# Third score tiles beside the first two, whole hidden tiles per pair, and part of the w_in split on ScalarE

**Trace summary.** One profiled execution on the slowest core, in us unless ns is written; L12 is line 12 of the kernel. 1 busy time (PEld: TensorE's weight loads), 2 busy tenths in 40 slices (PEclk: granted clock), 3 DMA queues, 4 the chain that ended last, 5 costly groups with the idle time before them and its releaser, 6 DMA issues.

```text
span 623.8 us, 8172 instructions
## 1 busy us (share of the span) xinstructions
PE 617.9 (99%) x3206; PEld 480.8 (77%) x3206; DVE 331.4 (53%) x565; ACT 258.3 (41%) x272; POOL 46.0 (7%) x46
## 2 busy tenths in 40 slices
PE   8999999999999999999999999999999999999998
PEld 4335666777777777777779999999988888888998
DVE  5986999998677677677663332222411121111221
ACT  7985455656555555555413322222411121111220
POOL 0115724700000000000000000000000000000000
PEclk9999999999999999999999999999999999999999
DMA  8432245342222222221014111222522234111501
GB/s 293 139 118 61 87 155 158 107 132 92 73 92 87 76 88 91 71 92 58 29 60 145 62 51 55 73 73 80 172 78 59 68 106 130 48 38 31 171 2 64
DMA packets 31863, 57.17 MB, mean 92 GB/s; under 512 B 3536, under 2 KB 18000, under 8 KB 31824
## 3 DMA queue, kind: packets, MB, share of 16 engines
q1 hardware_dynamic: 31824, 56.64, 28.0%
HBM read 40.11 MB, written 16.52 MB: 91 GB/s over the span
## 4 chain that ended last, share of the span: by engine, by line
PE 96%; ACT 2%; DVE 1%; issue 1%; DVEq 0%; ACTq 0%
PE banks L480 13%; PE banks L482 13%; PE banks L481 13%; PE banks L493 12%; PE banks L492 12%; PE banks L494 12%; PE banks L438 8%; PE banks L393 5%; PE banks L352 3%; PE banks L450 2%; PE banks L418 1%; ACT e L636 1%; PE banks L461 1%; PE banks L509 0%; ACT e L623 0%
## 5 line engine op out<-in xcount | busy, mean ns | idle before, releaser
L480 PE MATMUL banks<-x_hi,w_hi 128*128 128x448 f32 x384 | 142.9, 372 | 0.0
L482 PE MATMUL banks<-x_hi,w_lo 128*128 128x448 f32 x384 | 140.7, 366 | 0.0
L481 PE MATMUL banks<-x_lo,w_hi 128*128 128x448 f32 x384 | 140.6, 366 | 0.0
L493 PE MATMUL banks<-x_lo,w_hi 128*128 128x512 f32 (+2 forms) x384 | 139.4, 363 | 0.0
L494 PE MATMUL banks<-x_hi,w_lo 128*128 128x512 f32 (+2 forms) x384 | 139.4, 363 | 0.0
L492 PE MATMUL banks<-x_hi,w_hi 128*128 128x512 f32 (+2 forms) x384 | 139.4, 363 | 0.0
L821 DVE SCALAR_TENSOR_TENSOR x_lo<-e,beside,x_hi 128x512 fp32r<-128x512 f32 (+1 forms) x48 | 32.5, 684 | 115.4 <-ACT x_hi L650 115.4
L480 PEld LDWEIGHTS banks<-x_hi,w_hi 128*128 128x128 f32 x384 | 72.1, 188 | 15.0 <-issue 8.3
L650 ACT ACTIVATE x_hi<-e,beside 128x512 fp32r<-128x512 f32 (+1 forms) x48 | 31.7, 669 | 116.7 <-PE banks L494 116.7
L492 PEld LDWEIGHTS banks<-x_hi,w_hi 128*128 128x128 f32 x384 | 72.1, 188 | 9.0
L493 PEld LDWEIGHTS banks<-x_lo,w_hi 128*128 128x128 f32 x384 | 72.1, 188 | 8.9
(11 more groups left out here) (67 smaller groups left out, 551.3 us busy)
## 6 DMA issues: line engine op xcount, KB each, us to landing
hidden_scratch<-hidden_sb SPq DMA_DIRECT2D x48, 224.0 KB, 1.9
beside<-q_k SPq DMA_DIRECT2D x23, 448.0 KB, 3.9
e<-hidden_scratch SPq DMA_DIRECT2D x32, 256.0 KB, 2.7
e<-w_out SPq DMA_DIRECT2D x16, 384.0 KB, 3.0
work<-w_in SPq DMA_DIRECT2D x22, 256.0 KB, 5.5
v_sb<-v SPq DMA_DIRECT2D x24, 192.0 KB, 2.5
y_t<-beside SPq DMA_DIRECT2D x10, 256.0 KB, 2.1
e<-hidden_scratch SPq DMA_DIRECT2D x16, 160.0 KB, 2.2
```

What stands on the lines that cost most here:

```text
L480: nc.tensor.matmul(out, w_hi[:, j, w], x_hi[:, batch % 2, c, :], start=c == 0, stop=False)
L481: nc.tensor.matmul(out, w_hi[:, j, w], x_lo[:, batch % 2, c, :], start=False, stop=False)
L482: last = nc.tensor.matmul(out, w_lo[:, j, w], x_hi[:, batch % 2, c, :], start=False, stop=c == CT - 1)
L493: nc.tensor.matmul(out, w_hi[:, j, w], ring(x_lo, n), start=False, stop=False)
```

**Old kernel.**

| what | value |
|---|---|
| median of three runs | 625.81 us |
| the profiled execution: its own time | 625.56 us |
| the profiled execution: span | 623.8 us |
| TensorE matmul busy (PE) | 617.9 us, 99% |
| TensorE weight load busy (PEld, overlaps PE) | 480.8 us, 77% |
| VectorE busy (DVE) | 331.4 us, 53% |
| ScalarE busy (ACT) | 258.3 us, 41% |
| GpSimd busy (POOL) | 46.0 us, 7% |
| granted TensorE clock | full in all of 40 slices |

**Computes.**

```python
def _attn_ref(q, k, v, cap):
    scale = 1.0 / np.sqrt(q.shape[-1])
    scores = scale * np.matmul(q, k.transpose(0, 1, 3, 2))
    scores = cap * np.tanh(scores / cap)
    scores = scores - np.max(scores, axis=-1, keepdims=True)
    attn = np.exp(scores)
    attn = attn / (np.sum(attn, axis=-1, keepdims=True) + 1e-09)
    return np.matmul(attn, v).astype(np.float32)

def _moe_ref(x, w_in, w_out, s, b):      # x: (1792, 768)
    h = x @ w_in                         # w_in: (768, 2048)
    r = np.maximum(h, 0.0)
    g = s * (r * r) + b
    return (g @ w_out).astype(np.float32)
```

**Change tried.** The third score tile of pairs 7 to 23 is computed right behind the first two, into the two hidden banks, before the value product of the pair ahead; ScalarE reads it behind the first two with a tanh of its own, and the tail has a third tanh. Each pair has a whole number of hidden tiles beside it (2 or 3) in place of 16 chunks. The high halves of the last 18 pieces of w_in are made by ScalarE, two by two, and GpSimd makes the low halves alone; the loads of those pieces stand between stores of hidden tiles. In the reciprocals of the sums three copies become one-element reductions, and the reciprocal is taken at the four places where its result is wanted, in place of one reciprocal and four copies.

```diff
--- before.py
+++ after.py
@@ -33,10 +33,12 @@
 PIECE = 512
 JPP = PIECE // P
 PIECES = CT * FF // PIECE
-CHUNKS = JT * CT
-SHARE = CHUNKS // PAIRS
-
-EARLY = 2 * CT
+
+EARLY = 2
+
+FIRST_ENDS = (4, 6, 9, 11, 13, 16)
+ENDS = (3, 5, 8, 11, 13, 16)
+assert len(ENDS) == len(FIRST_ENDS) == PAIRS and ENDS[-1] == FIRST_ENDS[-1] == JT
 
 CONSTS = 8
 
@@ -90,7 +92,7 @@
         turned = sb("turned", [P, S], F32)
         parts = sb("parts", [P, 2 * BLOCKS], F32)
         quads = sb("quads", [BLOCK, P // BLOCK, 2 * BLOCKS], F32)
-        totals = sb("totals", [BLOCK, 2, 2 * BLOCKS], F32)
+        totals = sb("totals", [BLOCK, 2 * BLOCKS], F32)
         r_sum = sb("r_sum", [P, 2, S], F32)
         xt = sb("xt", [P, S], F32)
         recips = sb("recips", [P, 2, BLOCKS], F32)
...
@@ -194,16 +197,19 @@
 
             return p + 2
 
-        def chunks_of(batch, c):
-
-            if batch == 0:
-                share = (CHUNKS - EARLY) // PAIRS
-                return EARLY + share * c, EARLY + share * (c + 1)
-            return SHARE * c, SHARE * (c + 1)
-
-        def tiles_in(first, last):
-
-            return [j for j in range(JT) if first <= CT * j + CT - 1 < last]
+        def tails_group(p):
+
+            return (p - PAIRS) // 2
+
+        def tiles_beside(batch, c):
+
+            ends = FIRST_ENDS if batch == 0 else ENDS
+            first = EARLY if batch == 0 else 0
+            return range(ends[c - 1] if c else first, ends[c])
+
+        def first_tiles(batch):
+
+            return [tiles_beside(batch, c).start for c in range(PAIRS) if (batch + 1) * PAIRS + c + 1 < ALL] if batch < B - 1 else []
 
         def hidden_tile(n):
 
@@ -220,6 +226,11 @@
             place = w_in_place(piece)
             raw = work[:, place, :] if place < 4 else first_raw[:, place - 4, :]
             return raw
+
+        def pieces_beside(p):
+
+            first = CT + 4 + 4 * (p - PAIRS)
+            return range(first, min(first + 4, PIECES))
 
         def w_in_of(tensor, piece):
             f, c = divmod(piece, CT)
@@ -309,14 +320,18 @@
                     load_v(p + 2)
                 if p + 3 < ALL:
                     load_qk(p + 3)
-                if batch == 1 and c < 4:
-                    for piece in range(10 + 4 * c, min(14 + 4 * c, PIECES)):
+                if p == PAIRS:
+                    for piece in pieces_beside(p):
                         load_w_in(piece)
                 if p == PAIRS:
-                    for j in tiles_in(0, EARLY):
+                    for j in range(EARLY):
                         store_hidden(j)
-                for j in tiles_in(*chunks_of(batch - 1, c)):
+                for j in tiles_beside(batch - 1, c):
                     store_hidden((batch - 1) * JT + j)
+
+                    nth = 2 * (j - tiles_beside(batch - 1, c).start)
+                    for piece in pieces_beside(p + 1)[nth:nth + 2]:
+                        load_w_in(piece)
 
             for j in range(JT):
                 if j == 0:
@@ -352,6 +367,19 @@
                 return nc.tensor.matmul(banks[:, bank, 0:S], qk[rows, i, 1, t * P:(t + 1) * P], qk[rows, i, 0, :],
                                         start=True, stop=True)
 
+            def free_scores(p):
+
+                pe.wait_ge(first_read, first_group(p - 1))
+                if p == PAIRS + 1:
+                    pe.wait_ge(last_read, last_group(PAIRS))
+                elif p % 2:
+                    pe.wait_ge(tails_read, tails_group(p - 1))
+
+            def free_hidden(p):
+
+                batch, c = divmod(p - 1, PAIRS)
+                pe.wait_ge(relu_done, (batch - 1) * JT + tiles_beside(batch - 1, c).start)
+
             def first_scores(p):
                 if p == 0:
                     pe.wait_ge(lead_in, 16)
@@ -360,7 +388,7 @@
                     last.then_inc(first_done, 1)
                 pe.wait_ge(qk_in[p % QK_SLOTS], qk_loads(p))
 
-                if p > 0:
+                if 0 < p <= PAIRS:
                     pe.wait_ge(first_read, first_group(p - 1))
                 if p <= PAIRS:
                     for head in range(2 if p else 0):
@@ -370,7 +398,7 @@
                     for head in range(2):
                         last = row_scores(p, head, 1, 2 + head)
                 else:
-                    pe.wait_ge(last_read, last_group(p - 1))
+                    free_scores(p)
                     for t in range(FULL - 1):
                         for head in range(2):
                             last = row_scores(p, head, t, 2 * t + head)
@@ -470,6 +497,9 @@
                 if n == 0 and c == 0:
 
                     pe.wait_ge(last_read, last_group(PAIRS - 1))
+                if c == 0 and j in first_tiles(batch):
+
+                    pe.wait_ge(last_read, last_group((batch + 1) * PAIRS + first_tiles(batch).index(j) + 1))
                 if batch == 0 and c == 0 and j % JPP == 0:
                     pe.wait_ge(w_in_hi, CT * (j // JPP + 1))
                     pe.wait_ge(w_in_lo, CT * (j // JPP + 1))
@@ -539,24 +569,24 @@
             for p in range(PAIRS, ALL):
                 batch, c = divmod(p, PAIRS)
 
+
                 if p + 1 < SPLIT:
                     first_scores(p + 1)
+                    free_hidden(p + 1)
+                    last_scores(p + 1, G1)
                 elif p + 1 < ALL:
                     first_split_scores(p + 1)
+                    free_hidden(p + 1)
+                    last_split_scores(p + 1, G1)
                 values(p)
                 if p % 2:
                     tail_values(p - 1, 2)
-                if p + 1 < ALL:
-                    pe.wait_ge(first_read, first_group(p + 1))
-                    if p % 2:
-                        tail_scores((p + 1) // 2, 0)
-                    bank = 2 if p % 2 else 0
-                    if p + 1 < SPLIT:
-                        last_scores(p + 1, bank)
-                    else:
-                        last_split_scores(p + 1, bank)
-                for chunk in range(*chunks_of(batch - 1, c)):
-                    hidden_chunk(batch - 1, chunk)
+                    if p + 1 < ALL:
+                        pe.wait_ge(first_read, first_group(p + 1))
+                        tail_scores((p + 1) // 2, 2)
+                for j in tiles_beside(batch - 1, c):
+                    for c_in in range(CT):
+                        hidden_chunk(batch - 1, CT * j + c_in)
 
             for j in range(JT + 2):
                 if j < JT:
@@ -604,6 +634,12 @@
 
             def last_tanh(p):
                 act.wait_ge(last_done, p + 1)
+                if p > PAIRS:
+
+                    tile = tile_of(p, FULL - 1, 0)
+                    nc.scalar.activation(e[:, tile:tile + 2, :], hid[:, :, 0:S], ACT.Tanh, scale=tanh_scale
+                                         ).then_inc(last_read, 1)
+                    return
                 if p % 2 == 0:
                     act.wait_ge(tails_done, p // 2 + 1)
 
@@ -619,8 +655,21 @@
                 if p < PAIRS:
                     source = banks[:, G1:G1 + 2, 0:S] if p % 2 else banks[:, 2:2 + 4, 0:S]
                 else:
-                    source = banks[:, 0:2, 0:S] if p % 2 else banks[:, 0:4, 0:S]
+                    source = scores[:, :, 0:S]
                 nc.scalar.activation(e[:, group_of(p, 1), :], source, ACT.Tanh, scale=tanh_scale).then_inc(last_read, 1)
+
+            def w_in_high(piece):
+                act.wait_ge(w_in_in[w_in_place(piece)], w_in_loads(piece))
+                nc.scalar.copy(w_in_of(w_hi, piece), w_in_raw(piece).rearrange("p (j n) -> p j n", n=P)
+                               ).then_inc(w_in_hi, 1)
+
+            def tails_tanh(p):
+
+                act.wait_ge(tails_done, p // 2 + 1)
+                act.wait_ge(pv_done, products(p - 1))
+                act.wait_ge(e_sum_done, 3 * p)
+                nc.scalar.activation(e[:, G1:G1 + 2, :], scores[:, 2:G1, 0:S], ACT.Tanh, scale=tanh_scale
+                                     ).then_inc(tails_read, 1)
 
             def split_high(p):
                 place, i = p % QK_SLOTS, p % 2
@@ -633,6 +682,8 @@
 
             def exponential(p, group):
                 act.wait_ge(last_read if group else first_read, last_group(p) if group else first_group(p))
+                if group and p > PAIRS and p % 2 == 0:
+                    act.wait_ge(tails_read, tails_group(p))
                 nc.scalar.activation(e[:, group_of(p, group), :], e[:, group_of(p, group), :], ACT.Exp, scale=cap_c
                                      ).then_inc(exp_done, 1)
 
@@ -667,21 +718,29 @@
                 exponential(p, 0)
                 last_tanh(p)
                 exponential(p, 1)
-            for j in tiles_in(0, EARLY):
+            act.wait_ge(w_in_lo, CT)
+            for j in range(EARLY):
+                w_in_high(CT + 2 * j)
+                w_in_high(CT + 2 * j + 1)
                 rectify(j)
 
             for p in range(PAIRS, ALL):
                 batch, c = divmod(p, PAIRS)
```

(51 more changed lines are left out.)

**Outcome.** Change in run time: -0.57%.

The change makes the kernel faster: 622.1 us (median of six runs, 621.68 to 622.29) against 625.66 us (six runs, 625.38 to 625.82), a ratio of 0.9943 with a 95% interval of 0.993 to 0.9955. The profiled execution took 621.68 us, with a span of 619.7 us; the one before had 625.56 us and 623.8 us.

A forecast was written before the change was run, and what follows sets the result against it. The prediction took TensorE to bound the kernel, busy for 617.9 of 623.8 us. From 625.8 us it took off 3.4 us for gaps and added 1.6 us of costs: 624.0 us, range 622.4 to 625.9.

The forecast's parts named there:

- 0.2 us for each of 17 pairs, 3.4 us: Beside the hidden layer, the third score tile follows the first two, so one gap goes: 0.2 us a pair, 3.4 us.
- the costs: 1.6 us added: 0.9 us for ScalarE's copies at the start, 0.4 us in even pairs, 0.3 us for delayed first tanhs.
- one wait behind ScalarE's copies of w_in at the start: Four copies around two early rectifications end the second near 64.1 us; TensorE wants the banks near 63.2: 0.9 us.
- hidden tiles that have to wait until the third score tile is read: In nine even pairs hidden tiles wait for ScalarE to read the hidden banks: 0.05 us allowed each, 0.4 us.
- copies that delay a tanh: ScalarE's copies of w_in that delay a first tanh may cost 0.3 us more.
- The two allowances: 0.4 us for nine even pairs whose hidden tiles wait for ScalarE's read, and 0.3 us for copies delaying a first tanh.
- just fits: In an even pair ScalarE finishes reading the score tiles at 214.25 us; the hidden tile could start near 214.4.
- every hidden stretch as unchanged: Every matmul stays in place, so only small gaps between kinds of matmul, and waits, can move; no size given.
- The feared other side: ScalarE's copies, waiting in order for loads, hold up tanh or rectification in four pairs, 1.2 us each: 627.5 us; slower 0.11.

**Why the time fell, and why the forecast was too careful.**

The forecast was 624.0 us with a range of 622.4 to 625.9 us; 622.1 us were measured. It expected 1.8 us of gain and 3.6 us came.

**The main cause: the third score tile no longer stands between other kinds of work.** It is the largest term of the gain: 3.3 us, with 3.6 us measured in all. Before, the third score tile stood alone ahead of the hidden tiles, and its three steps took 0.80 us from its first weight load (230.19 us) to the first hidden one (230.99 us); behind the first two score tiles three steps take 0.6 us. The forecast gave 0.2 us for each of 17 pairs, 3.4 us. The trace shows 3.3 us (2.6 us less outside the hidden tiles, in spite of a new wait of 0.7 us): an even pair fell from 4.63 to 4.43 or 4.46 us outside its hidden tiles, an odd one from 6.29 to 6.09 or 6.12 us. With whole tiles alone, and the third score tile where it was, the pairs stayed at 4.63 and 6.29 us and the span was 1.5 us longer than before. This step of the forecast was right. The weight loads idle for 0.30 or 0.31 us between 64-row scores and 128-row hidden work, in either direction, and for 0.70 us where fp32 value products stood ahead. The Trainium skill, in "TensorEngine Tiling (Array Packing)", Key Properties, states that a change of the tiling mode drains the engine. These gaps agree with it; that the drain is their cause isn't shown, as no run changes the mode alone.

**The first step that failed: the costs.** The forecast took 1.6 us off for them, where 0.7 us came: 0.9 us for one wait behind ScalarE's copies of w_in at the start, 0.4 us for hidden tiles that have to wait until the third score tile is read, and 0.3 us for copies that delay a tanh. Only the wait at the start is there, 0.7 us: four copies stand around two rectifications on ScalarE (60.22 to 63.25 us), the third score tile of the next pair waits for the second, and that pair takes 5.59 us in place of the 4.86 us that it takes without the copies. With the high halves given back to GpSimd it is gone, and the kernel takes 621.23 us. That the forecast's 0.9 us came so near is in part luck: it had TensorE want the banks at 63.2 us and get them at 64.1 us, where without the wait the tile would have come at 62.31 us (0.38 us behind the step at 61.93 us) and came at 63.30 us, the one 0.9 and the other 0.8 us earlier. The two allowances were for nothing. In an even pair ScalarE has read the third score tile at 213.68 us and the hidden tile starts at 213.93 us, behind the same 0.70 us of idle that stood behind the value product before. The gap behind fp32 work hides the tanh. And the copies delay no tanh that matters: with and without them all other pairs take the same time to 0.01 us. The forecast had worked out that it "just fits", by 0.15 us, which the trace bears out with 0.25 us, and then charged for it all the same.

**The step that was missing: the pace inside the hidden tiles.** The forecast took every hidden stretch as unchanged, because its matmuls are the same. They aren't equally fast: a stretch runs at 202.7 or at 206.7 ns from one matmul to the next, whichever it has fallen into by its fourth step. Before, 528 matmuls beside pairs 12 to 22 ran at the longer step, and after only 198. This is 1.3 us, the larger of the two errors. Neither alone carries the forecast out of its range: 624.0 us less the 0.9 us overcharged is 623.1 us, and less the 1.3 us of pace 622.7 us. Both together, with 3.3 for 3.4 us, give 621.9 us, below the range and near the 622.1 us measured. The cause lies in what stands ahead, at least in part: one small fp32 matmul put between scores and hidden tiles in the even pairs of the kernel before turned all six even stretches beside pairs 12 to 22 to the short step and left the five odd ones long. The change moves the scores away, so that fp32 products come right before the hidden tiles: with whole tiles and the scores where they were, fifteen of seventeen stretches had the long step, and with the scores moved as well, four. But it is a tendency and no law. A 64-row float32r step put ahead of nine stretches in the kernel after turned only four to the long step, and one to the short; three stretches beside the first batch were short behind split scores before the change; and two stretches fell one way in one execution and the other way in another, with the same instructions up to there. What decides it stays open, also whether it is the kind of work ahead or the moment at which the stretch starts.

**The sum.** 3.3 us from the score tile and 1.3 us from the pace, less 0.7 us for the wait: 3.9 us. The spans differ by 4.1 us, about 0.2 us of it from ahead of the changed pairs, where two executions of the same kernel differ by 0.45 us, and the medians by 3.6 us.

**The feared other side** was ScalarE held up by copies that wait in order for their loads. In the trace ScalarE waits once for a load of w_in, 0.9 us, and TensorE waits for nothing then. Moving the high halves from GpSimd to ScalarE was nonetheless a loss, and GpSimd's part of it was not on the path: 621.23 us without the move and 622.1 us with it.

**What to carry to other kernels.**

On a TensorE that is busy for 99% of the span, look at the starts of the weight loads, not at the busy share: time can be in the changes between kinds of matmul. Putting like work together was worth 0.2 us a place here, times 17. Before charging a new dependency, look whether a gap that is there anyway covers it. And measure the pace of a long uniform stretch in both traces before calling it unchanged.

**What the runs showed of the hardware that was not expected.**

- Equal streams of float32r matmuls with 128 rows and 448 columns, each with its own weight load, run at one of two paces, 202.7 and 206.7 ns, with the granted clock full (1.00) in both. A stretch keeps its pace for all of 36 to 54 matmuls. The Trainium skill, in "TensorE: Matmul & The Clock Gate", Back-to-back issue gap, gives about 131 ns a matmul of 512 columns for a sustained stream of weight loads and matmuls, and a formula for the isolated warm gap that gives an estimate of 189 ns for 448 columns. No stretch here is as fast as either; the measurement decides.
- The weight loads idle for 0.31 us ahead of a hidden stretch behind split scores and for 0.70 us behind fp32 value or tail products. Not every fp32 matmul costs as much: behind a single one of 64 columns the first hidden load came 0.26 us after that matmul's own, where it comes 0.85 us after the last load of the value products (448 columns).
